# Attention weights in tiles of 64 keys, and the state part in tiles of one head

### What is the reference?

```python
# r, k, v: (4, 8, 768, 48)   w, u: (8, 48)
for t in range(S):
    kt, vt, rt = (k[:, :, t], v[:, :, t], r[:, :, t])
    cur = np.einsum('bhd,bhe->bhde', u[None] * kt, vt)
    y[:, :, t] = np.einsum('bhd,bhde->bhe', rt, state + cur)
    state = w[None, :, :, None] * state + np.einsum('bhd,bhe->bhde', kt, vt)

# layer 1: w_a, w_b (384, 1536), w_out (1536, 384)
x = ((x @ w_a) * (x @ w_b)) @ w_out
# layer 2: w_in (384, 2048), w_out (2048, 384)
h = x @ w_in
x = (h * np.clip(h + 3.0, 0.0, 6.0) / 6.0) @ w_out
```

### Which lines change?

The weights of a chunk are no longer computed as 128 keys by 128 steps. The first 64 keys are taken against all 128 steps and the last 64 keys against the last 64 steps alone; the block of late keys by early steps, which the mask leaves out, is not computed. For pairs 2 and 3 the halves of the partitions are exchanged: late keys lie on partitions 0 to 63 and early ones on 64 to 127, so that two pairs and both heads of each are on four parts of the array. The inputs in natural order, the diagonal and the mask are rolled by 64 for these pairs, and the order of steps in the table for k's decay too (`last_steps`). The unwritten quarter of each bank is written once at the start with zeros.

The wide part of the state product is done for one head at a time (48 rows by 32 columns, eight calls) instead of for a pair (112 rows by 64 columns with a zero block, four calls). The two kinds of heads get a third of y each, and the rows of the first layer's weights are ordered to suit. y for the later chunks now begins in the middle of a bank and ends in the next one, which the weights use too, so there are waits more. The increments of the third and fourth chunk move from slot 8 to slot 7.

```diff
-        def y_bank(q):
-            return acc_ps[:, 0] if q in (0, 2) else att_ps[:, 0]
+        def y_of(q):
+            at = 0 if q < B else TOK // 2
+            banks = acc_ps if q in (0, 2) else att_ps
+            return banks[:].rearrange("p a b -> p (a b)")[:, at:at + KC * CH]
...
-            return att_ps[:, 1, 0:NP * D]
+            return att_ps[:, 2, 0:NP * D]
...
         def weights(pe, q):
             pe.wait_ge(s_sc, q + 1)
             last = before(q)
+            if q > B:
+                pe.wait_ge(s_x_cut, last + 1)
...
-            for p in range(NP):
-                for half in range(2):
-                    rows = slice(HP * half, HP * half + D)
-                    mm = pe.matmul(a_banks(q)[half][:, p * CH:(p + 1) * CH], rk_at(q)[rows, 1, p, :],
-                                   rk_at(q)[rows, 0, p, :], start=True, stop=True)
-                    if p == NP - 1:
-                        mm.then_inc(s_P, 1)
+            early, late, lower, upper = slice(0, MID), slice(MID, CH), slice(0, MID), slice(MID, CH)
+            for p in range(NP // 2):
+                for keys, steps, places in ((early, slice(0, CH), ((p, lower), (p + 2, upper))),
+                                            (late, late, ((p + 2, lower), (p, upper)))):
+                    for half in range(2):
+                        rows = slice(HP * half, HP * half + D)
+                        for pair, part in places:
+                            out = a_banks(q)[half][part, pair * CH + steps.start:pair * CH + steps.stop]
+                            mm = pe.matmul(out, rk_at(q)[rows, 1, pair, keys], rk_at(q)[rows, 0, pair, steps],
+                                           start=True, stop=True, skip_group_check=True)
+                        if p == NP // 2 - 1 and keys is late:
+                            mm.then_inc(s_P, 1)
...
             for p in range(NP):
-                mm = pe.matmul(own_ps(q)[:, 2 * p:2 * p + 2], prod[0:W2, q % 2, p, :], u_col[0:W2, 2 * p:2 * p + 2],
-                               start=True, stop=True, skip_group_check=True)
+                whole, early, late = slice(0, CH), slice(0, MID), slice(MID, CH)
+                for steps, part in ((whole, whole),) if p < 2 else ((late, early), (early, late)):
+                    mm = pe.matmul(own_ps(q)[part, 2 * p:2 * p + 2], prod[0:W2, q % 2, p, steps],
+                                   u_col[0:W2, 2 * p:2 * p + 2], start=True, stop=True, skip_group_check=True)
...
         def increment(pe, q):
             if q >= B:
                 pe.wait_ge(s_kh, q - B + 1)
-                pe.wait_ge(s_A, 2 * q + 1)
+                pe.wait_ge(s_A, 2 * q + 2)
             else:
                 pe.wait_ge(*((s_kh_first, q + 1) if q < 2 else (s_kh_late, q - 1)))
                 pe.wait_ge(s_own_first, B)
                 if q >= 2:
-                    pe.wait_ge(s_A, 2 * B + 2)
+                    pe.wait_ge(s_A, 2 * B + 1)
...
             if earlier:
-                pe.wait_ge(s_state, PARTS * (q - B + 1))
+                pe.wait_ge(s_state, PARTS * max(B, q - B + 1))
+                pe.wait_ge(s_A, 2 * q + 2)
                 for p in range(NP):
-                    part = HP * (p % 2)
-                    pe.matmul(y_ps[part:part + HP, place(p // 2)], state[0:W2, q % B, p, 0:2 * EM],
-                              rk_at(q)[0:W2, 0, p, :], start=(p < 2), stop=False, skip_group_check=True)
+                    part = slice(EM * p, EM * (p + 1))
+                    for half in range(2):
+                        rows = slice(HP * half, HP * half + D)
+                        pe.matmul(main[half][part], state[rows, q % B, p, 0:EM], rk_at(q)[rows, 0, p, :],
+                                  start=True, stop=False, skip_group_check=True)
+                for p in range(NP):
+                    part = slice(EM * p, EM * (p + 1))
+                    pe.matmul(rest[part], state[0:W2, q % B, p, EM:EM + 2 * ER], rk_at(q)[0:W2, 0, p, :],
+                              start=False, stop=False, skip_group_check=True)
...
-            if t == 0 and slot in (2, 8):
+            if t == 0 and slot in (2, 7):
                 increment(pe, slot // 3)
                 increment(pe, slot // 3 + 1)
...
+        def clear_unwritten(pe):
+            for bank in a_banks(0) + a_banks(1):
+                pe.matmul(bank.rearrange("s (h t) -> s h t", h=NP)[:, :, 0:MID],
+                          idle[:, 0:P], idle[:, 0:NP * MID].rearrange("s (h t) -> s h t", h=NP), start=True, stop=True)
...
-                ins = nc.scalar.activation(A_at(q, half)[:, p, :], id_sb, ACT.Copy, scale=mine[:, h:h + 1])
+                ins = nc.scalar.activation(A_at(q, half)[:, p, :], id_sb[p // 2], ACT.Copy, scale=mine[:, h:h + 1])
...
-                dve.copy_predicated(A_at(q, half), causal_sb.unsqueeze(1).to_broadcast([P, NP, CH]),
-                                    a_banks(q)[half].rearrange("s (h t) -> s h t", h=NP)).then_inc(s_A, 1)
+                dve.copy_predicated(by_group(A_at(q, half)), causal_sb.unsqueeze(2).to_broadcast([P, 2, NP // 2, CH]),
+                                    by_group(a_banks(q)[half].rearrange("s (h t) -> s h t", h=NP))).then_inc(s_A, 1)
...
-            if t == 0 and slot == 8:
+            if t == 0 and slot == 7:
                 next_state(dve, 2)
                 next_state(dve, 3)
...
+        def last_steps(dve):
+            half = COARSE // 2
+            for pairs, i, j, n in ((slice(0, 2), 0, 0, COARSE), (slice(2, NP), 0, half, half), (slice(2, NP), half, 0, half)):
+                dve.tensor_tensor(out=coarse_s[0:W2, pairs, i:i + n], in0=coarse[0:W2, pairs, j:j + n],
+                                  in1=coarse[0:W2, pairs, half:half + 1].to_broadcast([W2, pairs.stop - pairs.start, n]),
+                                  op=ALU.mult).then_inc(s_steps, 1)
...
-                keep_warm(pe, 7)
+                clear_unwritten(pe)
...
+    for x in by_step:
+        x[:, :, :, H // 2:] = _np.roll(x[:, :, :, H // 2:], CH // 2, axis=2)
```

More of the change, by code:

```diff
@@ L64, in build @@
     EM, ER = 32, D - 32
-    HQ = H // 2
     PARTS = 4
@@ L123, in build @@
             nat = sb("nat", [P, RING, WIDE], of=att)
-            masks_sb = sb("masks_sb", [P, 2, P], of=att)
+            masks_sb = sb("masks_sb", [P, 4, P], of=att)
             u_all = sb("u_all", [P, H, D], of=att)
@@ L134, in build @@
             A = sb("A", [P, 2, 2, NP, CH], of=att)
-            state = sb("state_fast", [P, B, NP, 2 * D], of=att)
+            state = sb("state_fast", [P, B, NP, EM + 2 * ER], of=att)
         w_in2_first = sb("w_in2_first", [P, 2, KC, FIRST * P], F32R, align=ALIGN)
@@ L147, in build @@
         s_ldn = [sem(f"natural_loaded{j}") for j in range(RING)]
-        s_set, s_tabT = sem("table_chain"), sem("scale_tables_ready")
+        s_set, s_steps, s_tabT = sem("table_chain"), sem("last_steps_ready"), sem("scale_tables_ready")
         s_tab_sT, s_tab_ps, s_tab = sem("tab_sT_ready"), sem("tab_s_in_psum"), sem("tab_s_ready")
@@ L274, in d_bank @@
             if q < B:
-                return acc_ps[:, 1 + q, 0:NP * D] if q < 2 else att_ps[:, 2, (q - 2) * NP * D:(q - 1) * NP * D]
-            return att_ps[:, 1, 0:NP * D]
+                return acc_ps[:, 1 + q, 0:NP * D] if q < 2 else att_ps[:, 1, (q - 2) * NP * D:(q - 1) * NP * D]
+            return att_ps[:, 2, 0:NP * D]
         def own_ps(q):
@@ L306, in build @@
         st = stage[:].rearrange("p (c t) -> p c t", c=KC)
-        id_sb, causal_sb = masks_sb[:, 0], masks_sb[:, 1].bitcast(I32)
+        id_sb, causal_sb = [masks_sb[:, g] for g in range(2)], masks_sb[:, 2:4].bitcast(I32)
+        by_group = lambda x: x.rearrange("s (g h) t -> s g h t", g=2)
         w_col, u_col = w_u_col[:, 0], w_u_col[:, 1:3].rearrange("d a b -> d (a b)")
@@ L353, in load_x1 @@
             for h in range(H):
-                for c, rows, part in ((h // HQ, slice(0, EM), EM * (h % HQ)), (KC - 1, slice(EM, D), ER * h)):
+                for c, rows, part in ((1 + h % 2, slice(0, EM), EM * (h // 2)), (0, slice(EM, D), ER * h)):
                     n = rows.stop - rows.start
@@ L476, in pool_fast @@
                 cut_low(pool, m)
+            pool.wait_ge(s_steps, 3)
             table(nc.gpsimd, tab_sT[0:W2], coarse_s[0:W2, :, ::-1], fine[0:W2, :, FINE - 1::-1]).then_inc(s_tab_sT, 1)
@@ L560, in outputs @@
         def outputs(pe, q):
-            y_ps = y_bank(q)
             earlier = q >= B
-            place = lambda c: slice(c * CH, (c + 1) * CH)
+            rest, main = y_of(q)[:, 0:CH], [y_of(q)[:, (1 + half) * CH:(2 + half) * CH] for half in range(2)]
             if before(q) >= 0:
@@ L574, in outputs @@
                 increment(pe, q)
[L575 to L579, removed]
             pe.wait_ge(s_A, 2 * q + 2)
[L581 to L584, removed]
             for half in range(2):
                 for p in range(NP):
-                    part = EM * p
```

(32 more changed lines are left out.)

### Where does the old version spend its time?

The page is one execution under the profiler, slowest core; times in us unless marked ns, Lnnn a source line. Parts: engine busy times, 40 slices in busy tenths (PEclk is TensorE's granted clock), DMA queues, the critical chain, the costliest instruction groups (busy, mean ns, idle before and its releaser), DMA issues.

```text
span 941.5 us, 13442 instructions
## 1 busy us (share of the span) xinstructions
PE 934.4 (99%) x5568; PEld 768.2 (82%) x5568; DVE 367.9 (39%) x588; ACT 329.8 (35%) x652; POOL 179.5 (19%) x160
## 2 busy tenths in 40 slices
PE   9999999999999999999999999999999999999997
PEld 8878888888888888878888888888888888888886
DVE  6655434434442344243222334333343343343332
ACT  5644322332323322323221233343333433343333
POOL 3985201210211111100355590000000000000000
PEclk9999999999999999999999999999999999999999
DMA  8543202221212112113121230100100200100001
GB/s 278 182 152 104 73 34 81 72 81 41 66 51 84 52 51 72 64 51 118 51 76 44 65 102 1 34 34 0 45 24 1 68 0 1 68 1 1 33 1 38
DMA packets 24037, 56.33 MB, mean 60 GB/s; under 512 B 2336, under 2 KB 8224, under 8 KB 23968
## 3 DMA queue, kind: packets, MB, share of 16 engines
q1 hardware_dynamic: 19568, 46.74, 15.7%
q10 hardware_dynamic: 4400, 8.65, 2.4%
HBM read 45.95 MB, written 9.44 MB: 59 GB/s over the span
## 4 chain that ended last, share of the span: by engine, by line
PE 99%; issue 0%; DVE 0%; ACT 0%; POOL 0%; DVEq 0%; POOLq 0%
PE up_ps L623 32%; PE up_ps L701 21%; PE acc_ps L637 16%; PE acc_ps L715 10%; PE att_ps L715 10%; PE att_ps L525 2%; PE up_ps L661 1%; PE att_ps L570 1%; PE att_ps L583 1%; PE att_ps L588 1%; PE att_ps L578 1%; PE att_ps L556 1%; PE acc_ps L539 1%; PE up_ps L525 0%; PE acc_ps L583 0%
## 5 line engine op out<-in xcount | busy, mean ns | idle before, releaser
L623 PE MATMUL up_ps<-x_cut,w_up 128*128 128x512 f32 x1296 | 310.1, 393 | 0.0
L623 PEld LDWEIGHTS up_ps<-x_cut,w_up 128*128 128x128 f32 x1296 | 240.8, 188 | 53.9 <-issue 3.0
L818 ACT ACTIVATE g_cut<-tmp 128x512 fp32r<-128x512 f32 x168 | 106.2, 632 | 219.0 <-DVE tmp L1026 146.2
L1034 DVE SCALAR_TENSOR_TENSOR g_cut<-tmp,g_cut 128x512 fp32r<-128x512 f32 x168 | 124.2, 739 | 117.3 <-ACT g_cut L818 117.3
L637 PE MATMUL acc_ps<-g_cut,w_down 128*128 128x512 f32 x648 | 158.2, 392 | 0.0
L637 PEld LDWEIGHTS acc_ps<-g_cut,w_down 128*128 128x128 f32 x648 | 120.8, 188 | 26.4 <-issue 1.0
L1028 DVE SCALAR_TENSOR_TENSOR tmp<-tmp,up_ps 128x512 f32<-128x512 f32 x96 | 66.1, 688 | 183.0 <-ACT tmp L812 183.0
L812 ACT ACTIVATE tmp<-up_ps,three 128x512 f32<-128x512 f32 x96 | 66.2, 689 | 171.2 <-PE up_ps L701 171.2
L1026 DVE TENSOR_TENSOR tmp<-tmp,up_ps 128x512 f32<-128x512 f32 x72 | 49.5, 687 | 184.0 <-PE up_ps L623 184.0
L701 PE MATMUL up_ps<-x_cut,w_up 128*128 128x512 f32 x432 | 105.7, 389 | 0.0
L701 PE MATMUL up_ps<-x_cut,w_in_first 128*128 128x512 f32 x432 | 105.4, 389 | 0.0
(11 more groups left out here) (110 smaller groups left out, 576.7 us busy)
## 6 DMA issues: line engine op xcount, KB each, us to landing
nat<-in_natural SPq DMA_DIRECT2D x20, 704.0 KB, 5.9
rkT<-in_rk_turned SPq DMA_DIRECT2D x20, 448.0 KB, 4.2
w_raw<-in_moe_w_out SPq DMA_DIRECT2D x28, 192.0 KB, 2.4
layer_out_T<-stage ACTq DMA_DIRECT2D x6, 768.0 KB, 3.4
x_cut<-layer_out_T SPq DMA_DIRECT2D x6, 768.0 KB, 4.3
outT<-stage ACTq DMA_DIRECT2D x5, 768.0 KB, 3.3
w_raw<-in_moe_w_in SPq DMA_DIRECT2D x12, 256.0 KB, 5.0
first_rk<-in_rk_turned SPq DMA_DIRECT2D x4, 448.0 KB, 6.1
```

The costliest lines, as they stand in the source:

```text
L623: mm = pe.matmul(up_ps[:, m, :], w_up[i // PB][:, a, m, c, cols], x_cut[:, t % 2, b, c, :], start=(z == 0), stop=(z == len(order) - 1))
L818: nc.scalar.activation(g_cut[:, n % GR, HI, :], tmp[:, n % 2, :], ACT.Copy, scale=1.0 if n < TILES * N1 else 1.0 / 6.0).then_inc(s_gh, 1)
L1034: dve.scalar_tensor_tensor(out=lo, in0=tmp[:, n % 2, :], scalar=1.0 if n < TILES * N1 else 1.0 / 6.0, in1=hi.bitcast(F32), op0=ALU.mult, o ...
```

### How fast was the old version?

| what | before |
|---|---|
| median of 3 runs | 941.81 us (940.91 to 944.5) |
| profiled execution | 943.33 us, span 941.5 us |
| PE busy | 934.4 us (99%), 5568 instructions |
| PEld busy | 768.2 us (82%) |
| DVE, ACT, POOL busy | 367.9 us (39%), 329.8 us (35%), 179.5 us (19%) |
| chain that ended last | PE 99% of the span |
| granted TensorE clock | 0.999 |

### What happened to the run time?

Change in run time: -0.56%.

| | before | after |
|---|---|---|
| median | 941.36 us (940.46 to 944.5, 6 runs) | 935.99 us (935.08 to 938.34, 6 runs) |
| ratio, 95% interval | | 0.9944 (0.9925 to 0.9963) |
| profiled execution, span | 943.33 us, 941.5 us | 938.34 us, 936.5 us |
| PE busy, instructions | 934.4 us, 5568 | 928.7 us, 6122 |
| from the fifth chunk's weights to the start of layer 2 | 43.97 to 544.77, 500.80 us | 43.90 to 539.85, 495.95 us |

The change made the kernel 0.56% faster, 5.4 us by the medians and 5.0 us by the spans. Run again later beside other kernels it took 937.91 us against 941.75 us, ratio 0.9951 (0.9932 to 0.997).

What follows compares the result with a forecast made beforehand. TensorE, 99% busy, was taken to bound the kernel. Per step 0.20 us for weights and 0.15 for the state part, 0.35 times 20, 7.0 us, with 0.5 us net in the opening; predicted 934.6 us, range 931.0 to 940.0.

Steps and rivals of the forecast that it cites:

- only TensorE's own stream counts: Whole kernel: TensorE is 99% busy with all waits on it, so only shortening its stream can move the end.
- 4 us for the weights: Weights in the steady state: eight calls of 128 steps and eight of 64 save 0.20 us, 20 times.
- 3 us for the state part: Wide state part: four calls of 64 columns become eight of 32 by 48 rows, saving 0.15 us, 20 times.
- 0.5 us for the opening: Opening: four more weights calls save a little, the own weights' extra calls give part back; 0.5 us net.
- The milder failure: Weights stay bound by loading 128 columns a pair as before; only the state part's 3 us remain: 938.5 us.
- 32 records at 27 ns: Weights of a step: 32 records instead of 16, at 27 ns each, take 0.87 us.
- the narrow part, the increment and the products with A stay: State part of a step: the narrow state part, the increment and the products with A stay as before.
- What was said to have room: Increments at slot 7, from about 47.2 us: late keys end at 44.95, the first mask at about 46.2.
- The way to the other side: Small tiles don't overlap; each of 16 + 8 added records costs 27 ns, 0.65 us times 20: 955 us.

Runs made afterwards that it cites:

- the one place: The kernel after the change, with the increment moved between the wide and the narrow state part; 934.42 us, ratio 0.9916.
- the other: The kernel after the change, with the increment moved ahead of both state parts; 933.34 us, ratio 0.9906.
- one change more: The kernel after the change, with the increment in two halves, one between the state parts, one behind the narrow; 938.77 us, ratio 0.9969.

### Why the time fell by 5 us and not by 7

**The main cause: fewer columns for the weights, and nothing else.** Taking the weights in tiles of 64 keys without the masked block cut them from 1.09 to 0.83 us in each of 20 chunks, 5.2 us. With this part alone the kernel took 935.63 us against 941.43 before it, ratio 0.9939 (0.9919 to 0.996), as fast as with the whole change (935.99 against 941.36, ratio 0.9944). TensorE was 99% busy, so each us that its stream lost was a us of the kernel. That step of the forecast, that only TensorE's own stream counts, was right.

**The forecast of 934.6 us, 1.4 us from the 935.99 measured, was near in part by luck.** Its terms were 4 us for the weights, 3 us for the state part and 0.5 us for the opening; they add up to 7.5 us, while 934.6 stands for 7.2. The weights gave 5.3 us, more than their term, and that covered part of the 3 us of the state part, of which nothing came. The milder failure that I had named was the other way round: there the weights would gain nothing and the state part its 3 us.

**The size of the weights' gain was 0.20 us in the forecast, and the bound behind it was wrong.** I took 32 records at 27 ns, 0.87 us, as the limit. With the masked block computed again in the same 32 records the weights took 1.03 us in place of 0.83, and the part of the trace from the fifth chunk's weights to layer 2 grew by 4.92 us (the kernel took 941.33 us against 937.91 for the unaltered one on the same chip), so the stream of columns sets the time. Of the 0.26 us, four tiles instead of two gave 0.06 and the skipped block 0.20. The forecast came near by chance here, since 0.87 us lies close to 0.83.

**The state part was the step that failed: 0.15 us a chunk was forecast, 3 us in all, and nothing came.** Its own row did better than forecast, 0.59 to 0.38 us. I had written that the narrow part, the increment and the products with A stay. The shape and number of their calls did, their times didn't: the increment went from 0.36 to 0.49 us and the first products with A from 0.44 to 0.57 us in the 16 chunks that have an increment. With the state part alone the kernel took 942.95 us against 941.43, ratio 1.0012 (1.0 to 1.0025), and the part from the fifth chunk to layer 2 was 0.48 us longer than before. The term that was missing is the cost of a change of the tile's shape on TensorE, 0.13 to 0.15 us each by the rows. The change made the wide state part 64 rows by 32 columns and put the 128 by 64 increment behind the 128 by 32 narrow part, so a chunk had three changes where it had one. With one change less, by moving the increment alone, in either of two places, the part from the fifth chunk to layer 2 was 2.56 us shorter, 0.16 us a chunk. The kernel took 934.42 us with the one place and 933.34 with the other; beside the latter, on the same chip, the unaltered one took 937.91, a difference of which 2.56 us lie in that part. With one change more the part grew by 1.59 us, 0.10 us a chunk. With one change less the state part does gain something: 2.07 us of the 3, against the kernel with the weights' part alone.

The rows before could have told. The narrow part took 0.35 us for 8 records and the products with A, of the same shape, 0.44 us for 16; half of that is 0.22, so by my estimate 0.13 us of the narrow part was the change from the increment's shape. And in the four chunks without an increment, where 128 by 64 was directly followed by 128 by 32, the narrow part's weight loads stood still for 0.2 us. The Trainium skill says, in "TensorEngine Tiling (Array Packing)", Key Properties, that changing the tiling mode, and not just the tile, drains TensorE. The traces agree in so far as each change cost time; they don't show the draining itself. The price of 0.13 to 0.15 us for small float32 products is theirs.

The two halves add up to the whole in the part from the fifth chunk to layer 2: 5.34 us gained with the weights alone, 0.48 lost with the state part alone, 4.86, and 4.85 was measured. By rows it is 20 x 0.26 = 5.2 us for the weights, and for the state part 16 x 0.06 lost and 4 x 0.21 gained, 0.1 us lost. The rest, some 0.2 us, is not explained in full; a piece of it lies in the layer's products behind a chunk, 2.29 us in place of 2.28.

**The opening, forecast at 0.5 us, gave 0.1.** The first layer began at 27.64 instead of 28.14 us, so 0.5 us was gained there, but the fifth chunk's weights at 43.90 instead of 43.97. In this execution most of it was lost again at 39.5 us, where the weight loads waited 0.56 us for VectorE's product, at the end of a chain from a weight piece that landed at 34.86 us. In a second profile of the same kernel that wait was not there.

**What was said to have room had it.** The increments at slot 7 found the keys and the mask ready and waited for nothing. That the move itself is needed was not in the forecast: put back to slot 8 they made TensorE wait 1.23 us, once.

**The way to the other side, small tiles that don't overlap (955 us), did not come.** The eight records added in the state part and the 16 in the weights cost nothing that can be seen in their rows, which both went down.

### What carries over to other kernels?

Where several small products share TensorE, write down the array's shape (rows by columns) of each group in program order and count the changes; each cost 0.13 to 0.15 us here, and two of them ate up the 0.21 us that the smaller tile gained, so regroup by shape before making a tile smaller. A block that a mask throws away is worth skipping when the stream of columns is the limit: it gave 0.20 of 0.26 us here. And judge a change of half a per cent by a stretch of the trace between two fixed instructions, which agreed to 0.01 us between two profiles of one kernel whose medians differed by 2 us.

### What did the hardware show that I had not expected?

Work of unchanged shape got 30% longer by what ran ahead of it: 16 records of products with A took 0.44 us behind their own shape and 0.57 us behind another.

The opening takes more or less time from one execution to the next, and the ten profiles show two ways in which it gets longer, three of them the first and one the second.

In the first the idle products and the small ones behind them run at about half their speed from about 8 us on, though the granted clock shows 1.00, its full level of 2.4 GHz, from 3 to 13 us in either case. Eight records of idle products took 1.92 us in the profile of the kernel before and 1.00 us in that with the state part alone. The first layer began at 28.14 us in one and at 24.97 in the other. The chain of waits of the kernel before, and then of the state part alone:

```profile
8.11 1.92 PE up_ps L661 x8
```

```profile
7.38 1.00 PE up_ps L673 x8
```

The same kernel shows both: in the two profiles of the kernel after,

```profile
8.23 2.01 PE up_ps L679 x8
```

```profile
7.98 1.09 PE up_ps L679 x8
```

the first layer began at 27.64 and at 25.46 us and the spans were 936.5 and 934.4 us, while the time from the fifth chunk's weights to layer 2 was the same to 0.01 us. What picks the speed was not tried.

In the second way the granted clock does fall. In the profile with the increment between the state parts TensorE stood idle from 18.6 us on, for 1.87 us, until VectorE had cut the result of one of the first chunks, and between 19 and 20 us the granted clock fell to 0.50, the level of 1.2 GHz. It stayed there until about 26 us, when TensorE had been at work again since 20.5 us. Sixteen records of idle products took 3.71 us in it; in the second profile of the kernel after, where TensorE waited 0.18 us at that place, they took 1.98:

```profile
20.48 1.08 PE L602 MATMUL acc_ps<-first_A,first_v 128*32 128x128 f32 x16 [1.87 <-DVE x_cut L1002]
```

```profile
22.41 3.71 PE up_ps L680 x16
```

There the first layer began at 28.23 us. In 24 runs of the kernel before, 15 took 940.82 to 941.98 us and 9 took 943.01 or more; which of the two ways, or another, made a single run longer can't be told without its profile.
